# The start of attention: order of PE's first work, and who copies the first keys and the value means

**Trace summary.** How to read it: one execution, slowest core, us unless ns; L and a number is a source line. 1 busy time by engine, 2 the same in 40 slices (tenths; PEclk the granted TensorE clock), 3 DMA queues, 4 the chain that set the end, 5 groups by cost and what they waited for, 6 DMA issues and landing times.

```text
span 580.9 us, 9124 instructions
## 1 busy us (share of the span) xinstructions
PE 550.1 (95%) x2950; PEld 449.7 (77%) x2951; DVE 404.3 (70%) x891; ACT 287.4 (49%) x570; POOL 66.8 (11%) x141
## 2 busy tenths in 40 slices
PE   4699999999999998999999999999899999999994
PEld 3488878885788887788887777778688888888883
DVE  6747665768722329933257999999887787887782
ACT  5566767676222227732246566545544444544441
POOL 5101100003334300001210000000300000300002
PEclk9889999999999999999999999999999999999998
DMA  9945412390280005310122323200100000100001
GB/s 195 195 94 123 96 56 73 111 344 20 78 284 19 18 18 188 138 19 18 36 73 73 101 81 108 74 0 1 73 2 1 0 0 1 72 0 0 0 0 73
DMA packets 57630, 41.47 MB, mean 71 GB/s; under 512 B 33408, under 2 KB 47744, under 8 KB 57600
## 3 DMA queue, kind: packets, MB, share of 16 engines
q1 hardware_dynamic: 52912, 34.23, 21.0%
q0 software_dynamic: 2464, 6.83, 3.5%
q10 hardware_dynamic: 2224, 0.04, 0.2%
HBM read 38.32 MB, written 6.30 MB: 77 GB/s over the span
## 4 chain that ended last, share of the span: by engine, by line
PE 69%; DVE 13%; ACT 6%; issue 5%; DMA 3%; SPq 2%; POOL 0%; DVEq 0%; POOLq 0%; ACTq 0%
PE bank L1008 15%; PE bank L994 14%; PE bank L960 10%; PE bank L940 9%; PE bank L643 6%; PE bank L718 3%; DVE w_split_all L1696 3%; PE bank L693 2%; ACT act_l L1230 2%; DVE act_r L1683 2%; DVE g_split L1709 2%; DVE act_e L1677 2%; PE bank L723 2%; ACT act_l L1232 2%; PE bank L737 2%
## 5 line engine op out<-in xcount | busy, mean ns | idle before, releaser
L1008 PE MATMUL bank<-w_split_all,g_split 128*128 128x512 f32 x564 | 137.3, 393 | 2.1 <-ACT w_raw L1247 1.6
L994 PE MATMUL bank<-yT,w_split_all 128*128 (+1 forms) x576 | 138.6, 390 | 0.8 <-DVE w_split_all L1696 0.8
L1008 PEld LDWEIGHTS bank<-w_split_all,g_split 128*128 128x128 f32 x564 | 104.8, 188 | 28.7 <-ACT g_split L1240 5.1
L994 PEld LDWEIGHTS bank<-yT,w_split_all 128*128 128x128 f32 x576 | 108.0, 188 | 23.6 <-issue 1.2
L1230 ACT ACTIVATE act_l<-act_e,twos 128x512 f32<-128x512 f32 x48 | 34.8, 725 | 74.4 <-DVE act_e L1677 74.4
L960 PE MATMUL bank<-e_split,hT_slot 128*128 128x512 f32 x288 | 68.5, 394 | 0.0
L1631 DVE TENSOR_SCALAR h_slot<-bank 128x512 f32<-128x512 f32 x24 | 16.4, 690 | 74.6 <-PE bank L940 74.4
L940 PE MATMUL bank<-e_split,xT_slot 128*128 128x512 f32 x288 | 67.4, 390 | 0.0
L940 PEld LDWEIGHTS bank<-e_split,xT_slot 128*128 128x128 f32 x288 | 54.0, 188 | 11.1
L960 PEld LDWEIGHTS bank<-e_split,hT_slot 128*128 128x128 f32 x288 | 53.2, 188 | 10.5
L1224 ACT ACTIVATE act_e<-bank 128x512 f32<-128x512 f32 x48 | 28.6, 596 | 46.7 <-PE bank L994 46.7
(11 more groups left out here) (250 smaller groups left out, 750.0 us busy)
## 6 DMA issues: line engine op xcount, KB each, us to landing
e_raw<-in_moe_w_dram SPq DMA_DIRECT2D x32, 512.0 KB
w_raw<-in_moe_w_in_dram SPq DMA_DIRECT2D x16, 256.0 KB, 2.7
w_raw<-in_moe_w_out_dram SPq DMA_DIRECT2D x16, 256.0 KB, 3.0
k_raw<-in_k_dram SPq DMA_DIRECT2D x6, 512.0 KB, 6.6
q_raw<-in_q_dram SPq DMA_DIRECT2D x12, 256.0 KB, 3.2
v_tile<-in_v_dram SPq DMA_DIRECT2D x12, 256.0 KB, 4.8
x_store<-x_tile SPq DMA_DIRECT2D x12, 256.0 KB, 2.8
v_side<-v_tile SPq DMA_DIRECT2D x8, 80.0 KB, 3.2
```

The costliest lines, as they stand in the source:

```text
L994: last = pe.matmul(bank[:, HIDDEN_BANKS[f % 4], :], w_split(f)[:, wp, 0, c * P:(c + 1) * P], yT[:, yp, c, bass.ds(b * TB, TB)], start=(c = ...
L1008: last = pe.matmul(bank[:, OUT0 + t, :], g_split[:, f % 2, gp, t * P:(t + 1) * P], w_split(f)[:, wp, 1, :], start=(f == 0 and gp == 0 and ...
```

**Old kernel.**

| | before |
|---|---|
| median of 3 runs | 583.01 us (582.13 to 583.86) |
| the profiled execution | 582.68 us |
| its span, first to last instruction | 580.9 us |
| mean granted TensorE clock | 0.987 |
| busy: PE, DVE, ACT, POOL | 95%, 70%, 49%, 11% |
| chain that ended last, share of the span | PE 69%, DVE 13%, ACT 6%, issue 5%, DMA 3%, SPq 2% |

**Task.**

```python
B, H, S, D = 2, 8, 768, 64
block, window = (32, 16)
k_sum = k.reshape(B, H, nb, block, D).max(axis=3)
v_sum = v.reshape(B, H, nb, block, D).mean(axis=3)
mask_l = np.abs(pos[:, None] - pos[None, :]) < window
# scores with the keys inside the window, and with k_sum (+ log(block))
# softmax over both, then the product with [v, v_sum]
...
return _moe2_ref(x=_moe_ref(x=x, **moe_kwargs), **moe2_kwargs)
```

**Modification.** ScalarE copies both parts of the even heads' keys and one of two parts of the odd heads' keys for the first three pairs of tiles; DVE copies the other one. PE forms the value means of tiles 0 and 1, then the scores of tile 0, then the other means. The means are copied from PSUM for one tile of v_side, and GpSimd copies them to the other five; GpSimd also clears v_side1, which ScalarE did. The wait for the transfers into v_side stands in front of the first products with the values instead of in front of tile 0. ScalarE takes the second half's exponents of tile 0 after its first copy of pT_main, and the means after the second queries. DVE does the masked copies of tile 0 and the means ahead of seven small operations that prepare the routing.

```diff
--- before.py
+++ after.py
@@ -250,7 +250,7 @@
         names = """
             twos_made ident_made before_made masks_made means_made small_loaded ids_loaded
             k_loaded0 k_loaded1 k_loaded2 kT_even_psum kT_odd_psum kT_copied kT_copied_dve sides_copied sums_made sums_spread sums_spread_act edge_zeroed
-            v0_loaded0 v0_loaded1 v0_loaded2 v0_loaded3 v0_loaded4 v0_loaded5 v1_loaded side_zeroed0 side_zeroed1 vside_loaded0 vside_loaded1 probs_padded vsum_psum vsum_copied vsum_copied_dve
+            v0_loaded0 v0_loaded1 v0_loaded2 v0_loaded3 v0_loaded4 v0_loaded5 v1_loaded side_zeroed0 side_zeroed1 vside_loaded0 vside_loaded1 probs_padded vsum_psum vsum_copied vsum_copied_dve vsum_spread
             q_loaded qT_psum qT_copied scores_psum scores_made exp_made
             pT_main_psum pT_side_psum pT_main_copied pT_side_copied pv_psum inv_made x_made x_stored
             xT_psum xT_copied logits_psum logits_made dve_step gate_cleared gate_exp rank_psum
@@ -278,6 +278,14 @@
             src = bank[two * D:(two + 1) * D, at, :].rearrange("p (c g n) -> p c g n", c=NPAIR, g=2)
             return copy(dst[:, :, :, :, two], src)
 
+        def copies_by_act(m):
+
+            return 3 * (m + 1) if m < KB else 2 * (m + 1) + KB
+
+        def copies_by_dve(m):
+
+            return m + 1 if m < KB else 2 * (m + 1) - KB
+
         def keep_sums(copy, at, b):
 
             return copy(keysT[:, :, 1 + b * T:1 + (b + 1) * T, at + SUM:at + SIDE],
@@ -287,8 +295,7 @@
 
             r0 = odd * HALF + 2 * WINDOW
             src = bank[r0:r0 + NSUM, at, 0:HG * D].rearrange("p (c d) -> p c d", c=NPAIR)
-            return copy(v_side[b][r0:r0 + NSUM, :, :, odd * D:(odd + 1) * D],
-                        src.unsqueeze(1).broadcast_to([NSUM, T, NPAIR, D]))
+            return copy(v_side[b][r0:r0 + NSUM, 0, :, odd * D:(odd + 1) * D], src)
 
         block = ctx.enter_context(nc.Block())
 
@@ -470,8 +477,8 @@
             def sides(m):
                 lo = 2 * m + 1 if m % KB == 0 else 2 * m
                 hi = 2 * m + 3 if m % KB == KB - 1 else 2 * m + 4
-                pool.wait_ge(s["kT_copied"], 2 * m + 2)
-                pool.wait_ge(s["kT_copied_dve"], 2 * m + 2)
+                pool.wait_ge(s["kT_copied"], copies_by_act(m))
+                pool.wait_ge(s["kT_copied_dve"], copies_by_dve(m))
                 for at in (0, AFTER):
                     g.tensor_copy(keysT[:, :, lo:2 * m + 2, at + NXT:at + PRV],
                                   keysT[:, :, lo + 1:2 * m + 3, MAIN:MAIN + WINDOW]).then_inc(s["sides_copied"], 1)
@@ -500,9 +507,25 @@
             pool.wait_ge(s["before_made"], 3)
             g.tensor_copy(before[:, :], before_f[:, :]).then_inc(s["before_made"], 1)
 
+            def spread_means(b):
+
+                pool.wait_ge(s["before_made"], 4)
+                pool.wait_ge(s["sums_spread"], b + 1)
+                pool.wait_ge(s["vsum_copied"], b + 1)
+                pool.wait_ge(s["vsum_copied_dve"], b + 1)
+                for odd in range(2):
+                    r0 = odd * HALF + 2 * WINDOW
+                    mean = v_side[b][r0:r0 + NSUM, :, :, odd * D:(odd + 1) * D]
+                    g.tensor_copy(mean[:, 1:T], mean[:, 0:1].broadcast_to([NSUM, T - 1, NPAIR, D])).then_inc(s["vsum_spread"], 1)
+                    pool.wait_ge(s["vsum_spread"], 2 * b + odd + 1)
+
+            spread_means(0)
+            g.memset(v_side1[:, :], 0.0).then_inc(s["side_zeroed1"], 1)
+
             for m in range(KB, NKT):
                 sides(m)
             spread_sums(1)
+            spread_means(1)
 
             def low_weights(f):
                 pool.wait_ge(s["w_hi"], f + 1)
@@ -656,11 +679,11 @@
                 for odd in range(2):
                     turn_keys(m, odd, 2 * m + odd)
 
-            def value_means(b, at):
+            def value_means(b, at, tiles=range(T)):
 
                 if b == 1:
                     pe.wait_ge(s["v1_loaded"], 16 * T)
-                for t in range(T):
+                for t in tiles:
                     if b == 0:
                         pe.wait_ge(s[f"v0_loaded{t}"], 16)
                     for odd in range(2):
@@ -669,7 +692,8 @@
                         vt = v_tile[b][:, t, :].rearrange("p (c two d) -> p c two d", two=2, d=D)[:, :, odd]
                         last = pe.matmul(bank[r0:r0 + BLOCK, at, 0:HG * D].rearrange("p (c d) -> p c d", c=NPAIR), mean_w[:, t, :], vt,
                                          start=(t == 0), stop=(t == T - 1), tile_position=(0, r0))
-                last.then_inc(s["vsum_psum"], 1)
+                if t == T - 1:
+                    last.then_inc(s["vsum_psum"], 1)
 
             SB, PM, PS, OB, TBK = 0, 4, 5, 6, 7
             LB, LCOL = LOGIT_AT
@@ -739,7 +763,7 @@
 
             transpose_q(0)
             pe.wait_ge(s["means_made"], 4)
-            value_means(0, OB)
+            value_means(0, OB, range(0, 2))
 
             pe.wait_ge(s["edge_zeroed"], 8)
             pe.wait_ge(s["sides_copied"], 4 * KB)
@@ -747,11 +771,11 @@
             pe.wait_ge(s["sums_spread_act"], 1)
             score(0, 0)
             score(0, 1)
+            value_means(0, OB, range(2, T))
             pe.wait_ge(s["qT_copied"], 1)
             transpose_q(1)
             pe.wait_ge(s["small_loaded"], 32)
             pe.wait_ge(s["probs_padded"], 1)
-            pe.wait_ge(s["vside_loaded0"], 64)
 
             FB = SB + 3
 
@@ -796,10 +820,15 @@
                 if is_first:
                     pe.wait_ge(s["vsum_copied"], 1)
                     pe.wait_ge(s["vsum_copied_dve"], 1)
+                    pe.wait_ge(s["vside_loaded0"], 64)
+                if i == 1:
+                    pe.wait_ge(s["vsum_spread"], 2)
+                if i == T + 1:
+                    pe.wait_ge(s["vsum_spread"], 4)
                 weigh_values(i, 0)
                 if not is_first:
                     if keys_before is not None:
-                        pe.wait_ge(s["kT_copied_dve"], 2 * keys_before)
+                        pe.wait_ge(s["kT_copied_dve"], copies_by_dve(keys_before - 1))
                     if means_before:
                         pe.wait_ge(s["vsum_copied"], 2)
                         pe.wait_ge(s["vsum_copied_dve"], 2)
@@ -817,7 +846,7 @@
                     score(i + 1, 1)
                 if more >= 2:
                     if m is not None:
-                        pe.wait_ge(s["kT_copied"], 2 * m + 2)
+                        pe.wait_ge(s["kT_copied"], copies_by_act(m))
                     elif not is_first:
 
                         pe.wait_ge(s["xT_copied"], i)
@@ -1053,6 +1082,8 @@
 
             for m in range(KB):
                 keep_even_keys(m, 2 * m)
+                act.wait_ge(s["kT_odd_psum"], m + 1)
+                keep_keys(a.copy, 1, 0, m, 2 * m + 1).then_inc(s["kT_copied"], 1)
 
             def keep_even_means(b, at):
                 act.wait_ge(s["vsum_psum"], b + 1)
@@ -1090,19 +1121,15 @@
                 keep_sums(a.copy, 0, b).then_inc(s["sums_spread_act"], 1)
 
             keep_q(0)
-            act.wait_ge(s["twos_made"], 1)
-            a.activation(v_side1[:, :].rearrange("p g c n -> p (g c n)"), twos[:, 0:1].broadcast_to([P, T * NPAIR * P]), ACT.Copy,
-                         scale=0.0).then_inc(s["side_zeroed1"], 1)
             spread_sums(0)
+            exponents(0, 0)
+            keep_q(1)
             keep_even_means(0, 6)
-            keep_q(1)
-            exponents(0, 0)
-            exponents(0, 1)
 
             def tile_step(i, is_first=False, more=2, m=None):
                 keep_main(i, 0)
+                exponents(i, 1)
                 if not is_first:
-                    exponents(i, 1)
                     keep_xT(i - 1)
                 keep_main(i, 1)
                 if m is not None:
@@ -1284,13 +1311,13 @@
 
             def keep_odd_keys(m, at):
                 dve.wait_ge(s["kT_odd_psum"], m + 1)
-                for two in range(2):
+                for two in range(1 if m < KB else 0, 2):
                     keep_keys(d.tensor_copy, 1, two, m, at).then_inc(s["kT_copied_dve"], 1)
 
             def sum_keys(m):
 
-                dve.wait_ge(s["kT_copied"], 2 * m + 2)
-                dve.wait_ge(s["kT_copied_dve"], 2 * m + 2)
+                dve.wait_ge(s["kT_copied"], copies_by_act(m))
+                dve.wait_ge(s["kT_copied_dve"], copies_by_dve(m))
                 for g in range(2 * m, 2 * m + 2):
                     last = d.tensor_reduce(sums[:, :, SPT * g:SPT * (g + 1)],
                                            keysT[:, :, g + 1, MAIN:MAIN + P].rearrange("p c (n k) -> p c n k", k=BLOCK), AX.X, ALU.max)
@@ -1367,6 +1394,11 @@
                 done(d.tensor_tensor(bias[:, m], bias_in[:, 1 - m, :].unsqueeze(1).broadcast_to([P, G, E]),
                                      id_f[:, m, :].unsqueeze(2).broadcast_to([P, G, E]), ALU.mult))
             done(d.tensor_tensor(bias[:, 0], bias[:, 0], bias[:, 1], ALU.add))
+
```

(9 more changed lines are left out.)

**Effect.** Change in run time: -0.67%.

The changed kernel takes 579.51 us (median of 11 runs, 576.37 to 579.91) against 582.45 us before (11 runs): 2.9 us less by the medians. The ratio is 0.9933 with a 95% interval of 0.9917 to 0.995; it goes with the means of the runs, 578.58 and 582.48 us, which lie 3.9 us apart, because 4 of the 11 runs took 578 us or less. The profiled execution took 577.95 us, span 576.1 us, mean clock 0.994; the one before had a span of 580.9 us and 0.987.

What follows compares the result with a forecast made beforehand. PE was taken to be held by the loads into v_side, landing at 23.95 us; products moved at most 3.1 us earlier, partly lost to the clock, leave 2 to 3 us: 580.6 us, range 577.3 to 582.8.

Steps and rivals of the forecast that it cites:

- early probabilities: Tile 0 on ScalarE and DVE: exponents end near 19.5 us, transposes and next scores near 20 to 22, before v_side lands.
- The sum: Products with the values on PE: start at 24.1 instead of 27.2 us, at most 3.1, worth 2 to 3 us in all.
- the condition: PE's clock, low from 22 us, returns to full at the same moment; the 3 us moved ahead are then worth about 2.
- The transfers as the end of the wait: Value rows into v_side, issued after the last value tile, land as before at 23.95 us; the products start at about 24.1.
- The way to no gain: GpSimd's copies and clearing of v_side1 hold up DVE, some 3 us on the chain, with longer low clock: 585 us; slower 0.07.
- The third copy on ScalarE: Keys' copies: spares DVE two or three copies of 0.7 us before its last key maxima, which end some 1.8 us sooner.
- some 4 us more: PE's clock after 22 us: gain beyond the 2 to 3 us if the clock didn't fall at all.

**Why the prediction was right, and where its steps were off.**

**What made the kernel faster.** Before, PE waited until 24.2 us for the transfers into v_side and only then transposed the first probabilities and made the next scores; the products with the values started at 27.24. With the change these two pieces are done by 22 us and the products start at 24.20, when the transfers land. That is 3.04 us in the profiled executions, and PE is the chain from there. Two opposite runs show that this is the cause: with only the wait put back in front of the transposes the kernel took 581.98 us (0.9992 of before), with all other parts of the change in place; with only the wait moved, in the kernel before, it took 582.15 us (0.9993). Neither the early probabilities nor the wait's place gives anything measurable without the other. The low clock is the other part of it: at full clock the two pieces take 1.7 us instead of 3.05, and with the change the low stretch was also shorter in the profiled execution.

**The size.** The prediction was 580.6 us, 2 to 3 us less than before; the kernel took 579.51 us, 2.9 us less than the 582.45 us of the kernel before in the same comparison. The sum began with 3.1 us for the products, which was 3.04 in the trace, and counted it as about 2, because the work moved ahead would partly have run at full clock anyway. That size is borne out: the two pieces took 3.05 us at the low clock before, and 1.70 us at full clock. With PE's idle stretch filled in both kernels, the clock at full and the transfers landing within 0.02 us of each other, the products start at 25.41 us with the change and at 27.13 without.

The step that was off is the condition: that the clock would return at the same moment, 33.7 us. In the profiled execution it was below full only from 26 to 30 us, instead of from 23 to 34, and at the first key transposes the kernel was 4.47 us ahead: 3.04 at the products and 1.43 more between them and the keys. Of these 4.47 us some 1.7 are the order at full clock, and the other 2.8 are the clock (an estimate, from the 1.72 us above). The forecast had a gain from the clock only for the case that it didn't fall at all.

Other executions had less of that. Of 11 runs 7 had a mean clock of 0.990 or 0.991 and took 579.5 to 579.9 us, 4 had 0.994 to 0.996 and took 576.4 to 578.0. At the same mean clock of 0.990 the kernels took 582.3 us before (median of 11) and 579.6 with the change (median of 5), a difference of 2.7. This doesn't give the move alone: with only the wait put back, five runs at 0.987 took 582.2 us against 583.1 before (12 runs), 0.9 us less at equal mean clock, though the products start no earlier there. Near full clock (0.995 to 0.997) the two filled kernels took 577.4 and 579.7 us (medians of 5 and of 3), 2.3 apart. So the order itself is worth 1.7 to 2.7 us by these measures, and how the median gain of 2.9 is split between order and clock stays open. That the median fell within the forecast's 2 to 3 us is in part luck, since the clock took less than was assumed. When the clock was low in the runs at 0.990 no trace shows.

**How the probabilities got early.** The prediction had the last key maxima 1.8 us sooner, the first scores at 15.3, the exponents' end near 19.5, the transposes and the next scores from 20 to 22, and the products at 24.1. The trace has 1.9, 15.22, 19.3 (for the first half's exponents), 20.1 to 21.9 and 24.20. Reading the order of each engine's list, and adding up durations from the rows, was enough for this.

**The transfers as the end of the wait.** Predicted to land as before, they did: 23.96 for 23.95 us. Their issue hangs on the last value tile, which the change doesn't touch.

**The way to no gain.** The prediction named GpSimd's copies and clearing as what might hold up DVE. This was real, and only just missed the chain. Ahead of each copy of pT_side DVE makes p_eps, an operation on 128x4 elements. In the changed kernel the first half's p_eps ended at 21.44, 0.06 us before GpSimd began; only the second half's p_eps was caught, 0.43 us instead of 0.17, off the chain. With the first keys' copies shared two and two again, DVE copied its means 3.1 us later (22.32 for 19.19), slot_num and p_eps took 1.19 and 1.27 us beside GpSimd's copies instead of 0.18 and 0.17, the products with v_side waited until 27.40, and the kernel took 580.56 us (0.9965). With the means spread by ScalarE and DVE again, the clearing began at 22.84, p_eps took 2.60 us, the products with v_side waited until 26.24, and the kernel took 579.97 us (0.9961). In both traces the clock was low for longer as well (3.4 us lost from 25 us on, for 1.7), so how much of the lost gain is DVE's delay stays open. The third copy on ScalarE was credited to the right place, time for the probabilities, but the prediction missed what that time protects: DVE must be done with the first half's p_eps before GpSimd starts.

The Trainium skill, "SBUF — State Buffer", section "Who interferes with whom", says that DVE and GpSimd have one pair of ports in common, that it is an exclusive lock for a whole instruction, and that copies and tensor-scalar operations of DVE can need it. The traces agree: the small operations end within 0.02 us of GpSimd's instruction (26.67 and 26.65, 25.51 and 25.50), while the copy of pT_side, which reads PSUM, took its usual 0.42 us beside GpSimd's copy at 21.68, and the reciprocal behind p_eps, also 128x4, its usual 0.18 us beside the clearing at 24.12.

**The clock.** The prediction said that some 4 us more would be gained if the clock didn't fall at all. With PE's idle stretch filled by 18 unused transposes the changed kernel took 577.40 us, 1.6 us less by the ratios (0.9933 - 0.9906 = 0.0027 of 582), with intervals that meet at 0.992. But v_side landed 1.4 us later in its profile, and the products started 1.2 us later, so this is not the price of the clock alone. The changed kernel's own runs say more: at 0.990 and 0.991 they took 579.5 to 579.9 us, at 0.995 and 0.996 576.4, some 3.2 us less and below the filled kernel at the same mean clock (576.75 to 577.83). So the low clock costs some 3.2 us between these two groups of runs, and the 4 us are neither confirmed nor refuted. In the kernel before, 24 unused transposes took the median down by 1.4 us (580.93 for 582.35), and in an execution at full clock the first key transposes came 3.1 us earlier with the products at the same moment.

**What to carry to other kernels.**

Put a wait for a transfer in front of the first piece of work that reads what it brings, and then see that the work ahead of it is ready in time: either half alone was worth nothing measurable here (0.9992 and 0.9993), together 0.9933. Before giving work to GpSimd, look at which DVE operations will run beside it, the shortest too, because one of 128x4 elements lasted until GpSimd's instruction ended. The fall of the clock that follows an idle stretch of PE can cost more than the stretch: PE idled for 2.3 us here, and between the runs of the changed kernel at 0.990 and those at 0.995 lie some 3 us. So the clock of each run is looked at before a gain is given to the move of an instruction, and a trace of either kernel at full clock says what the move is worth by itself (1.7 us here, of 4.47 in the profiled executions).

**What the runs showed of the hardware.**

A DVE operation on 128x4 elements (p_eps) took 2.60 us beside a GpSimd memset of 128x3072, and 0.17 us without it, though it reads nothing that GpSimd touches.

An idle stretch of PE of 2.3 us, between 21.9 and 24.2 us, was followed by a fall of the clock at 26 us, when PE had been busy again for 1.8 us. One slice ahead of it, the slice of the fall and the slice of the return, of the changed kernel:

```profile
25.00:26.00 1.00, 1.00 (x11) 1.00 (x11) 0.00 (x0) 0.00 (x0) 1.00 (x1) 1.00 1.16 315
26.00:27.00 1.00, 1.00 (x6) 0.67 (x6) 0.32 (x1) 0.74 (x2) 0.78 (x1) 0.54 1.21 300
...
29.00:30.00 1.00, 1.00 (x10) 1.00 (x8) 0.39 (x4) 0.59 (x1) 0.00 (x0) 0.76 0.69 163
```

PE does 11 operations in the first slice and 6 in the second, with both slices fully busy: the busy share doesn't show the clock. By the chains, the eight score products behind them took 1.53 us here and 0.82 us with the stretch filled by 18 unused transposes. With it filled the same slice reads:

```profile
26.00:27.00 1.00, 1.00 (x11) 1.00 (x11) 0.00 (x0) 0.00 (x0) 0.89 (x1) 1.00 0.81 208
```

The fall differs from run to run of one kernel, 0.990 to 0.996 in mean clock and 3.5 us in time (576.37 to 579.91). The Trainium skill, "TensorE: Matmul & The Clock Gate", section "What's actually happening", says that the engine's default is the throttled state, that activity releases it, and that the same kernel shows different numbers of slow products from run to run; the spread of these 11 runs agrees with the last of these.
